# Gate ranks and the next batch's split tokens on GpSimd, gate weights one head later

### What does this kernel compute?

```python
logits = x @ w_gate                       # x (4, 576, 512), w_gate (512, 4)
topk = np.argpartition(-logits, 2, axis=-1)[..., :2]
sel = np.take_along_axis(logits, topk, axis=-1)
w = np.exp(sel - sel.max(-1, keepdims=True))
w /= w.sum(-1, keepdims=True) + 1e-09
for e in range(4):
    q, k, v = x @ wq[e], x @ wk[e], x @ wv[e]          # (576, 64) each
    scores = np.where(causal, -1000000000.0, 0.125 * (q @ k.transpose(0, 2, 1)))
    a = softmax(scores)                                # max taken off, sum + 1e-09
    ye = a @ v @ wo[e]
    out += (w of expert e, 0 where e is not in topk) * ye
```

### Which lines change?

The gate ranks of a batch leave VectorE (13 instructions) and become 19 instructions of GpSimd, ahead of its split of V; comparisons are a subtraction and a test against zero, and the maximum is picked out by rank. ScalarE's four `x2hi` copies of the next batch, VectorE's one `x2lo` subtraction and GpSimd's three become four copies and four subtractions of GpSimd, in a row, once the last Q projection of the second pair is done. The exp and the weights of the gate, and so five VectorE instructions, come one head (five score tiles) later. The prologue's tokens are split as before.

```diff
--- before.py
+++ after.py
@@ -360,7 +360,6 @@
         SEQ_C = [a[0], K[1][0], a[1], K[1][1], a[2], Q[1][0], a[3], Q[1][1], a[4]] + b
         SEQ_C += [V[0], c[0], OUT[0], V[1], c[1], V[2], c[2], OUT[1], c[3], OUT[2], c[4]]
         SEQ_C += [d_[0], V[3], OUT[3], d_[1], OUT[4], V[4], d_[2]] + K[0] + [d_[3]] + Q[0] + [d_[4]]
-        X2_STEP = 5
         phC.bodies = B
         phC.plan, phC.per, phC.per_bank = lay_ring(
             SEQ_C, size, V + K[0] + Q[0], lambda x: x[0] != "OUT",
@@ -368,9 +367,9 @@
 
 
         gate_step, gate_in, gate_exped = sem("gate_step"), sem("gate_in"), sem("gate_exped")
+        rank_step = sem("rank_step")
         y_hi, y_lo = sem("y_hi"), sem("y_lo")
         x2_hi, x2_lo, x2_zero, x2_lo_pool = sem("x2_hi"), sem("x2_lo"), sem("x2_zero"), sem("x2_lo_pool")
-        POOL_X2 = 3
         o_stored = [sem(f"o_stored{i}") for i in range(NT)]
         w_in, w_hi, w_cut, c_consts = sem("w_in"), sem("w_hi"), sem("w_cut"), sem("c_consts")
         WEIGHTS_IN = 3 * E + 2
@@ -762,8 +761,47 @@
                 last = pool.memset(ylo[u][:, S:SP_].bitcast(F32), 0.0)
             last.then_inc(c_consts, 1)
 
+            def gate_ranks(batch):
+
+                steps = 18
+                step = [0]
+                x = ve[:, :, NQ:NV]
+                top, rank, largest = g1[:, 0, :].unsqueeze(2), gw[:, 2], gw[:, 0]
+
+                def chain(ins):
+                    step[0] += 1
+                    ins.then_inc(rank_step, 1)
+                    pool.wait_ge(rank_step, at(step[0], steps, batch))
+                    hold(pool)
+
+                chain(pool.tensor_copy(rank, rank0[:, :, :]))
+                for n in range(1, E):
+                    wins = ge[:, :, 0:E - n]
+                    chain(pool.tensor_tensor(wins, x[:, :, 0:E - n], x[:, :, n:E], ALU.subtract))
+                    chain(pool.tensor_single_scalar(wins, wins, 0.0, ALU.is_ge))
+                    chain(pool.tensor_tensor(rank[:, :, n:E], rank[:, :, n:E], wins, ALU.add))
+                    chain(pool.tensor_tensor(rank[:, :, 0:E - n], rank[:, :, 0:E - n], wins, ALU.subtract))
+
+                chain(pool.tensor_single_scalar(largest, rank, 0.5, ALU.is_lt))
+                chain(pool.tensor_tensor(largest, largest, x, ALU.mult))
+                chain(pool.tensor_tensor(largest[:, :, 0:2], largest[:, :, 0:2], largest[:, :, 2:4], ALU.add))
+                chain(pool.tensor_tensor(top, largest[:, :, 0:1], largest[:, :, 1:2], ALU.add))
+                chain(pool.tensor_single_scalar(gw[:, 3], rank, 1.5, ALU.is_lt))
+                assert step[0] == steps
+                pool.tensor_tensor(gw[:, 0], x, top.to_broadcast([P, NT, E]), ALU.subtract).then_inc(gate_in, 1)
+
+            for e_ in range(E):
+                last = pool.memset(rank0[:, :, e_], float(E - 1 - e_))
+            last.then_inc(c_consts, 1)
+            pool.wait_ge(c_consts, 9)
+
             def values_c(d, kind):
                 wait_values(pool, kind, d)
+                if kind != "first":
+
+                    pool.wait_ge(gate_step, at(0, 5, d))
+                hold(pool)
+                gate_ranks(d)
                 for u in range(2):
                     pair = at(u, 2, d)
                     src = ve[:, :, 2 * u * D:2 * (u + 1) * D].rearrange("p t (h c) -> p t h c", h=2)
@@ -771,7 +809,12 @@
                     pool.wait_ge(v_part, at(2 * BODIES_A + u + 1, 2, d))
                     pool.tensor_tensor(dst[1], src, dst[0], ALU.subtract).then_inc(phC.v_split, 1)
                     if u == 0 and kind != "last":
-                        for j in range(POOL_X2):
+
+                        pool.wait_ge(phC.filled, at(units(phC, kind, Q[1][1])[0].end, phC.per, d))
+                        hold(pool)
+                        for j in range(DT):
+                            pool.tensor_copy(x2hi[:, j:j + 1, 0:S], xTv[:, bass.ds(at(DT + j, DT, d), 1), :]).then_inc(x2_hi, 1)
+                        for j in range(DT):
 
                             pool.wait_ge(x2_hi, at(DT + j + 1, DT, d))
                             hold(pool)
@@ -1030,8 +1073,7 @@
                 if isinstance(count, int) and count == 1:
                     pe.wait_ge(x2_lo, DT)
                     return
-                pe.wait_ge(x2_lo, at(POOL_X2, DT - POOL_X2, count))
-                pe.wait_ge(x2_lo_pool, at(-POOL_X2, POOL_X2, count))
+                pe.wait_ge(x2_lo_pool, at(-DT, DT, count))
 
             def project(c, d, x, count):
 
@@ -1319,16 +1361,12 @@
                 for x, c in phC.plan[kind]:
                     if x[0] == "S":
                         act_step(act, phC, c, d, *x[1:])
-                        if x[1:] == (0, 0, 0):
+                        if x[1:] == (0, 1, 0):
                             gate_exp(d)
                         if x[1:] == (0, 1, 3) and exists(d, -1):
                             scaled(d, 1, at(0, 2, d))
                         if x[1:] == (1, 1, 3):
                             scaled(d, 0, at(1, 2, d))
-                        step = NT * (2 * x[1] + x[2]) + x[3] - X2_STEP
-                        if 0 <= step < DT and kind != "last":
-
-                            x2_split(d + 1, step)
                     elif x[0] in "QK":
                         qk_c(c, d, x)
                     elif x[0] == "V":
@@ -1603,9 +1641,8 @@
             for n, (lo_, raw, hi_) in enumerate(((wkl, wk_raw, wkh), (wql, wq_raw, wqh), (wol, wo_raw, woh))):
                 weight_low(DT + n + 1, lo_[:, :, :], raw[:, :, :], hi_[:, :, :])
 
-            GATE = 17
-            x = ve[:, :, NQ:NV]
-            top, total = g1[:, 0, :], g1[:, 1, :]
+            GATE = 5
+            total = g1[:, 1, :]
 
             def wide(a):
                 return a.unsqueeze(2).to_broadcast([P, NT, E])
@@ -1620,25 +1657,9 @@
                     dve.wait_ge(gate_step, at(step[0], GATE, batch))
                 return chain
 
-            def gate_ranks(batch, kind):
-
-
-                wait_values(dve, kind, batch)
+            def gate_weights(batch):
+
                 chain = chain_of(batch, 0)
-                rank = gw[:, 2]
-                chain(dve.tensor_reduce(top, x, AX.X, ALU.max))
-                chain(dve.tensor_copy(rank, rank0[:, :, :]))
-                for n in range(1, E):
-                    chain(dve.tensor_tensor(ge[:, :, 0:E - n], x[:, :, 0:E - n], x[:, :, n:E], ALU.is_ge))
-                    chain(dve.tensor_tensor(rank[:, :, n:E], rank[:, :, n:E], ge[:, :, 0:E - n], ALU.add))
-                    chain(dve.tensor_tensor(rank[:, :, 0:E - n], rank[:, :, 0:E - n], ge[:, :, 0:E - n],
-                                            ALU.subtract))
-                chain(dve.tensor_single_scalar(gw[:, 3], rank, 1.5, ALU.is_lt))
-                dve.tensor_tensor(gw[:, 0], x, wide(top), ALU.subtract).then_inc(gate_in, 1)
-
-            def gate_weights(batch):
-
-                chain = chain_of(batch, 12)
                 dve.wait_ge(gate_exped, at(1, 1, batch))
                 chain(dve.tensor_tensor(gw[:, 1], gw[:, 1], gw[:, 3], ALU.mult))
                 chain(dve.tensor_reduce(total, gw[:, 1], AX.X, ALU.add))
@@ -1650,9 +1671,6 @@
                 dve.wait_ge(y_hi, at(u + 1, 2, batch))
                 dve.tensor_tensor(ylo[u][:, 0:S], y[:, :], yhi[u][:, 0:S], ALU.subtract).then_inc(y_lo, 1)
 
-            for e_ in range(E):
-                dve.memset(rank0[:, :, e_], float(E - 1 - e_))
-            gate_ranks(0, "first")
             for x_, c in phC.plan["prologue"][NT:]:
                 qk_unit(c, -1, x_)
             dve.wait_ge(c_consts, 7)
@@ -1670,7 +1688,7 @@
                         dve_pt(dve, phC, d, NT * g + i)
                         if (h, i) == (0, LAG - 1) and exists(d, u - 1):
                             dve_invert(dve, phC, d, u, gate_w[:, :, 2 - 2 * u:4 - 2 * u])
-                        if (u, h, i) == (0, 0, 2):
+                        if (u, h, i) == (0, 1, 2):
                             gate_weights(d)
                         if i == SCALE_STEP and exists(d, g - 2):
                             dve_add(dve, phC, d, g - 2)
@@ -1680,12 +1698,8 @@
                             y_low(1, d - 1)
                         if (u, h, i) == (1, 1, 4):
                             y_low(0, d)
-                        if POOL_X2 <= NT * g + i - X2_STEP < DT and kind != "last":
-                            x2_low(d + 1, NT * g + i - X2_STEP)
                     elif x_[0] in "QK":
                         qk_unit(c, d, x_)
-                    elif x_ == V[-1]:
-                        gate_ranks(d + 1, "middle")
 
             bodies(dve, phC, body_c)
             D_C = phC.bodies
```

### What does the profiler show before the change?

The page is one execution under the profiler, slowest core; times in us unless marked ns, Lnnn a source line. Parts: engine busy times, 40 slices in busy tenths (PEclk is TensorE's granted clock), DMA queues, the critical chain, the costliest instruction groups (busy, mean ns, idle before and its releaser), DMA issues.

```text
span 1022.2 us, 16696 instructions
## 1 busy us (share of the span) xinstructions
PE 910.1 (89%) x5228; PEld 767.9 (75%) x5228; DVE 511.2 (50%) x1338; ACT 454.8 (44%) x1158; POOL 163.0 (16%) x151
## 2 busy tenths in 40 slices
PE   7999999989838999999999999999878889778884
PEld 4777777777636888888888888889877768767763
DVE  4787888888728533311221131121446674756661
ACT  3778787777715332111111011011337465566562
POOL 3536354444120000000000000000012020020000
PEclk9999999999969999999999999999988889999897
DMA  8556555564201232300000000000000111112111
GB/s 201 149 142 155 133 150 138 140 150 111 64 12 42 64 122 74 72 0 1 1 1 1 1 1 1 1 0 2 1 24 24 36 36 59 30 39 62 44 59 59
DMA packets 94852, 61.31 MB, mean 60 GB/s; under 512 B 68288, under 2 KB 76720, under 8 KB 94800
## 3 DMA queue, kind: packets, MB, share of 16 engines
q1 hardware_dynamic: 93600, 60.33, 22.3%
q10 hardware_dynamic: 1200, 0.30, 0.1%
HBM read 41.53 MB, written 4.92 MB: 45 GB/s over the span
## 4 chain that ended last, share of the span: by engine, by line
PE 76%; DVE 8%; issue 7%; ACT 3%; DMA 3%; POOL 1%; SPq 0%; DVEq 0%; ACTq 0%; POOLq 0%
PE slot L786 10%; PE slot L788 9%; PE slot L787 9%; PE ptp L830 7%; PE ptp L786 7%; PE ptp L788 7%; PE ptp L787 7%; PE O L856 6%; PE slot L810 4%; PE slot L811 4%; DMA KX<-QK 2%; PE slot L908 2%; DVE QK L1435 1%; PE ptp L840 1%; PE slot L814 1%
## 5 line engine op out<-in xcount | busy, mean ns | idle before, releaser
L1113 ACT ACTIVATE Pb<-biased,row_min 64x576 f32<-64x576 f32 (+4 forms) x240 | 144.8, 603 | 120.1 <-DVE row_min L1365 118.4
L1565 DVE SCALAR_TENSOR_TENSOR hlo<-ptp,hhi 128x512 fp32r<-128x512 f32 (+1 forms) x80 | 51.0, 638 | 282.6 <-ACT hhi L1253 282.6
L1253 ACT ACTIVATE hhi<-ptp 128x512 fp32r<-128x512 f32 (+1 forms) x80 | 44.4, 555 | 325.3 <-PE ptp L788 325.3
L830 PE MATMUL ptp<-identf,Pb 128*128 128x128 f32 (+1 forms) x720 | 116.5, 272 | 38.2 <-issue 36.6
L1376 DVE TENSOR_TENSOR PTlo<-ptp,PThi 128x320 fp32r<-128x320 f32 (+4 forms) x240 | 116.1, 484 | 22.2 <-ACT PThi L1126 18.7
L810 PE MATMUL slot<-QK 128*128 128x288 f32 (+4 forms) x288 | 103.2, 363 | 20.4 <-DMA KX<-QK 18.7
L830 PEld LDWEIGHTS ptp<-identf,Pb 128*128 128x128 f32 (+1 forms) x720 | 74.5, 144 | 59.2 <-issue 53.2
L786 PE MATMUL ptp<-uhi,w1hi 128*128 128x512 f32 (+1 forms) x320 | 118.2, 369 | 0.0
L787 PE MATMUL ptp<-ulo,w1hi 128*128 128x512 f32 (+1 forms) x320 | 118.1, 369 | 0.0
L786 PE MATMUL slot<-hhi,w2hi 128*128 128x512 f32 (+1 forms) x320 | 117.9, 368 | 0.3 <-DVE hlo L1565 0.3
L788 PE MATMUL ptp<-uhi,w1lo 128*128 128x512 f32 (+1 forms) x320 | 118.0, 369 | 0.0
(11 more groups left out here) (158 smaller groups left out, 1786.2 us busy)
## 6 DMA issues: line engine op xcount, KB each, us to landing
KX<-QK SPq DMA_DIRECT2D x48, 288.0 KB, 3.9
ncum<-neg_cum SPq DMA_DIRECT2D x32, 288.0 KB, 3.9
norm<-factors SPq DMA_DIRECT2D x48, 144.0 KB, 3.1
qkn<-in_q SPq DMA_DIRECT2D x32, 128.0 KB, 3.1
vn<-in_v SPq DMA_DIRECT2D x32, 128.0 KB, 3.0
w1raw<-in_moe_w_ch SPq DMA_DIRECT2D x16, 256.0 KB, 2.8
w2raw<-in_moe_w_ch SPq DMA_DIRECT2D x16, 256.0 KB, 3.0
out<-osb SPq DMA_DIRECT2D x16, 256.0 KB, 2.0
```

Source lines behind the costliest of these rows:

```text
L830: last = pe.transpose(ptp[n % 2][:, j * w:(j + 1) * w], Pb[i][0:w, j * P:(j + 1) * P], identf[0:w, 0:w])
L1113: act.activation(Pb[i][0:w, 0:n], biased[0:w, m % 2, 0:n], ACT.Exp, bias=row_min[0:w, m % 10:m % 10 + 1], scale=-1.0, accum_out=row_sum[u] ...
L1565: dve.scalar_tensor_tensor(out=hlo[f % 2][:, 0:n], in0=hidden_bank(c, f), scalar=0.0, in1=hhi[f % 2][:, 0:n], op0=ALU.max, op1=ALU.subtrac ...
```

### How fast was the old version?

| what | before |
|---|---|
| median of three runs | 1022.09 us (1021.63 to 1028.9) |
| profiled execution | 1024.05 us, span 1022.2 us |
| busy in the span | PE 910.1 us (89%), DVE 511.2 us (50%), ACT 454.8 us (44%), POOL 163.0 us (16%) |
| from 732 us to the end (290.2 us) | PE 229.75, DVE 171.07, ACT 159.93, POOL 34.10 us busy, granted clock 0.89 |
| TensorE waits for the `KX` DMA there | 16.0 us in 4 waits |
| gate ranks, third batch | VectorE, 866.21 to 870.53 us, 13 instructions |
| gate weights, third batch | VectorE, 889.63 to 890.65 us, 5 instructions |
| `x2hi` copy of 128x576 | ScalarE, 0.67 us |
| last projection that reads the old tokens, third batch | TensorE, ends at 894.1 us |

### What happened to the run time?

The kernel now needs 1.1% less time.

| | before | changed |
|---|---|---|
| median | 1023.97 us (17 runs, 1021.13 to 1030.57) | 1012.52 us (17 runs, 1008.42 to 1020.68) |
| profiled execution, span | 1024.05 us, 1022.2 us | 1019.25 us, 1017.1 us |
| DVE, ACT, POOL busy in the span | 511.2, 454.8, 163.0 us | 499.1, 447.5, 191.9 us |
| from 732 us to the end | 290.2 us, PE busy 229.75 us, clock 0.89 | 285.1 us, PE busy 228.54 us, clock 0.88 |

The ratio is 0.989, with a 95% interval from 0.9865 to 0.9914: faster by 1.1%, 11.45 us between the medians. The profiled execution of the changed kernel is a long one of its spread, so its span lies only 5.1 us under the one of before; what follows compares stretches of the two traces, not the whole spans.

What follows compares the result with a forecast made beforehand. TensorE was taken to bound the program, waiting twice a batch in the last stage for chains through VectorE; 10 + 2.5 + 10 - 4, about 18.5 us less, gave 1004 us, range 996 to 1012 us.

Steps and rivals of the forecast that it cites:

- the price of the weights' new place: Gate weights near 901.5 us and scaling may stand behind GpSimd's subtractions: 1 to 1.5 us lost a batch, 4 us in all.
- The two gains: TensorE's waits for VectorE chains shrink: at the next pair 10 us plus 2.5 us in the prologue, before the V projection 10 us.
- The handover to the next pair of experts: Without ranks on VectorE, TensorE's 3.55 us stand shrinks: about 3.2 us a batch, 10 us in three, prologue 2.5 us.
- The token split: GpSimd finishes copies and subtractions near 903 us, before TensorE's 905.5: 2.5 us wait and 1 us clock, 10 us in three batches.
- the ranks on GpSimd: Ranks and V split on GpSimd may take 10 us, harmless because V is first wanted some 20 us later.

### Why was the prediction wrong?

The forecast was 1004 us (996 to 1012), some 18.5 us less than before; the measured ratio of 0.989 is 11 us less, and the median, 1012.52 us, lies just past the range. The direction was right. The step that failed is the price of the weights' new place: "1 to 1.5 us a batch, 4 us in all". It measured 8 us. The two gains, forecast at 22.5 us together, measured 19 us (16 to 23 us); that is the rest of the miss.

**The main cause, outright.** Two moves gained and one lost. With the ranks alone on GpSimd the kernel took 0.988 of the time before, with the tokens alone 0.9902, and with both, weights left in the first head, 0.9811, which is 19 us. Putting the weights into the second head, where the change has them, brings that to 0.989 and gives 8 us back (4 to 12 us by the intervals, 5.7 us by the medians). The same step from first to second head costs 8 us when only the ranks have moved (0.988 to 0.9961; 5.3 us by the medians). The kernel with the two moves alone took 1006.79 us, inside the range.

**What that place costs is VectorE time in front of a score tile.** In the second head no projection stands between the score tiles, so TensorE has little to do while a tile passes from VectorE's minimum through ScalarE's exp to its own transposes. Ahead of the fourth tile's minimum VectorE already has, from the second batch on, a sum (0.69 us) and the scaling of the output (0.76 us). The five weights instructions join them. In the third batch TensorE's gap before the transposes grew from 1.06 us to 3.80 us, 2.74 us, and VectorE's instructions account for it within 0.2 us: the weights' own time is 1.02 us, they stand still beside GpSimd for 1.26 us more, and the scaling for 0.58 us. (The scaling stands still as long with the weights in the first head, where it takes 1.33 us; that part belongs to the tokens, not to the place of the weights.) The forecast charged only the standing still, and treated the weights' own 1 us as moved, not as added to the chain that sets the end.

**The collision with GpSimd is the larger part of it.** In four batches the weights take 10.3 us in their new place, 4.1 us of it their own and 6.2 us standing still. In the kernel in which the four token subtractions of GpSimd are cut to 8 columns each, the first batch has nothing of GpSimd beside the weights. They take 1.02 us there, and the V projection starts 21.17 us after the pair's first score, as with the weights in the first head (21.13 us); in the changed kernel, where they take 3.76 us, it starts after 24.72 us. So in the first batch, where no sum and no scaling stand in that head, the place by itself costs nothing. In the third batch of the kernel with the short subtractions, the gap is 2.93 us in place of 3.80 us: the scaling is back at 0.76 us, but a weights instruction stands 1.13 us in place of 0.17 us beside another GpSimd instruction, the V split of the second pair. As a whole that kernel took 0.9829 of the time before, so 6 us came back, with an uncertainty of nearly 5 us; in that, too, the scaling has its part.

With the weights in the third head, where the V and output projections lie between the tiles and where no GpSimd instruction ran beside them, the kernel took 997.8 us, 0.9755 of the time before. Being later costs nothing. No run takes GpSimd's work away from the weights in the later batches and leaves them in the second head, so what the place costs there without a collision is read from the rows and was not isolated.

**Which instructions stand still.** In the changed kernel VectorE's instructions with two inputs in SBUF stretch beside GpSimd's work, and so does the one-input TENSOR_SCALAR: 1.13 us for 128x5 elements that take 0.17 us alone, and 1.34 us for the scaling that takes 0.76 us. TENSOR_REDUCE (0.17 us) and RECIPROCAL (0.19 us) among the same five did not, nor did those that take an input from PSUM: the sum takes 0.69 us in either case. The Trainium skill says of the port pair that VectorE and GpSimd share, in SBUF — State Buffer, section "SBUF: two separate sides", that of a VectorE instruction with two SBUF inputs, or in a 2-port mode, and a GpSimd instruction, whichever starts first "gets the pair for the whole instruction; the other fully blocks". By that rule, the trace agrees, and GpSimd loses too: one of its rank instructions, 0.21 us elsewhere, took 0.70 us beside VectorE's scaling.

**It is charged in four batches, not three.** The tokens are split in three batches, and the forecast's 4 us is 1 to 1.5 us in three. The weights are made in four. In the last batch, where GpSimd splits no tokens at all, they took 1.98 us beside its V split, and TensorE stood 2.83 us before the same transposes.

**The handover to the next pair of experts was forecast at 3.2 us a batch, 10 us in three, and 2.5 us in the prologue.** The stretch from the start of the last `ve` copy, which brings the gate logits that the ranks are made of, to the next pair's first score shrank by 1.78 us in the prologue and by 1.45, 2.01 and 2.62 us in the batches, 7.9 us in all. In the batches the path was another one than forecast. TensorE's wait before that score, for the exchange of K by DMA, was to shrink; it was 3.52, 3.55 and 3.60 us and is 3.79, 3.50 and 3.06 us. What went are gaps of 1.35, 1.49 and 1.60 us ahead of the transposes between the K and the Q projections. In two of the three batches the last to arrive after the change is VectorE's low part of Q, which stands in line behind a score tile and the low part of `y`; beside GpSimd's V split that low part of `y` took 1.35 and 1.06 us, and 0.75 us in the third. The whole-kernel measure of the ranks alone, 12.3 us with an interval from 8.6 to 15.9 us, is higher than what these stretches hold; where the rest lies was not found.

**The token split came out in sum, in part by luck.** It was forecast at 10 us in three batches, 2.5 us of a wait and 1 us of clock in each, with GpSimd done before TensorE asks. Alone it gave 10.0 us (0.9902, with an interval from 6 to 14 us). GpSimd was in time: its eight instructions took 8.0 us, forecast at 8.5 to 9, and were done 5 us before the V projection began (896.25 and 901.30 us). But before the change TensorE waited for the last subtraction in two of the three batches only (1.99 and 2.52 us; in the first 0.05 us). More of the gain was clock than forecast: from the pair's first score to the V projection of the second batch TensorE was busy for 24.28 us at a granted clock of 0.78 before, and for 19.93 us at 0.93 with the tokens alone on GpSimd.

**No engine waits for the ranks on GpSimd.** They take 8.1 us there in place of 4.3 us on VectorE, and the V split behind them ends 11.1 us after the last `ve` copy starts, where it ended 3.1 us after it; no engine's wait in the trace ends with it. Forecast at 10 us for both; it was 10.5 us. The later V split has one price, told above: it now stands beside the low part of `y`.

### What carries over to other kernels?

When small instructions are moved along an engine's program, look at what the bottleneck engine has to do at the new place: in a stretch where tiles only follow one another, VectorE time ahead of a tile is paid once the slack is used up. Price a change of place as an addition to the chain at the new place, even if the old place gives the same instructions back; count the batches in which it stands; and take the instructions at the length that they have beside their neighbour there (here 2 to 3.8 us in place of 1 us). And where a change joins several moves, run each alone: here two of the three parts gave 19 us and the third took about 8 us of it.

### What did the runs show of the hardware?

A chain of tiny dependent instructions on GpSimd costs about 0.4 us a step (0.20 to 0.27 us, then 0.18 us until the next one starts, with a semaphore between), against 0.21 us from start to start on VectorE, for 5 to 20 elements a partition. This holds where neither engine holds up the other.

What TensorE loses in gaps is not all. From 732 us to the end TensorE did the same projections and products in the changed kernel and in the one with the weights in the third head; its idle time differs by 9 us and its busy time by 12 us, with a granted clock of 0.88 in one and 0.93 in the other. The V projection of the third batch is an example. These are windows over it, first in the changed kernel, where it follows the 3.80 us gap, then with the weights in the third head, where it follows one of 1.54 us (stretch and length, then busy time and number of instructions of PE, PEld, DVE, ACT and POOL, granted clock, DMA share, GB/s):

```profile
901.30:903.90 2.60, 2.60 (x13) 2.59 (x12) 1.28 (x2) 0.49 (x2) 0.00 (x0) 0.50 0.00 0
```

```profile
887.90:889.30 1.40, 1.40 (x13) 1.40 (x12) 0.94 (x2) 1.02 (x3) 0.60 (x1) 1.00 0.00 0
```

The same 13 matmuls took 2.60 us at a granted clock of 0.50 (1.2 GHz) and 1.40 us at 1.00 (2.4 GHz). So a new wait may cost more than its own length. But the clock was also at 0.50 without so long a gap: with the weights in the first head it stood there from 888 to 892 us in the third batch, where the longest gap in the 5 us before was 0.81 us, and the V projection after it ran at 1.00. That the gaps make the difference in clock over the whole stage was not isolated, and the changed kernel's own executions spread from 1008.42 to 1020.68 us.
